# A three-stage fp32 kernel: the LayerNorm gain moved from the down weights to the centred tile, the variance root to the result, and the split of the down weights from GpSimd to ScalarE and VectorE

### What does this kernel compute?

```python
h = x @ w_in                              # 2304 x 512 @ 512 x 1024
e = np.exp(h - np.max(h, axis=-1, keepdims=True))
sm = e / (np.sum(e, axis=-1, keepdims=True) + 1e-09)
solu = h * sm
mu = np.mean(solu, axis=-1, keepdims=True)
var = np.mean((solu - mu) ** 2, axis=-1, keepdims=True)
ln = (solu - mu) / np.sqrt(var + 1e-06) * g_ln
return (ln @ w_out).astype(np.float32)    # 2304 x 1024 @ 1024 x 512
```

### What was edited?

The gain `gl` becomes a 128 x 1024 tile (the gain repeated on every partition, 512 KB), loaded by SyncE between the loads of `in2` and `out2`, with a semaphore of its own; the small load of the gain at the start is dropped. `norm` is parted in two. `centre(t)` writes `lnv` = (solu - mean) x gain in one instruction with two tensors and needs the mean alone; it stands before `xt_part(2)` for tile 0 and at the place of `norm` for the others. `finish_rstd(t)` makes the corrected root in four small instructions, into one of four columns `rstd`; for tile 0 it stands behind `row_max(1)`. `keep_y(t)` multiplies by that column. GpSimd no longer touches `out2`: `w2_part(n)` of ScalarE copies unit n into `w2out_hi`, that of VectorE subtracts into `w2out_lo` and frees the buffer. Units 0 and 1 stand before `soft(0)` and `row_max(0)`, units 2 and 3 before `variance(0)` and `row_max(1)`. `do_solu` also waits for the variance of the tile before, since it no longer follows it by way of `lnv`.

```diff
-        gl = sb("gl", [P, NC2])
+        gl = sb("gl", [P, F2])
+        rstd = sb("rstd", [P, 4])
...
-                if u >= 2:
+                if u >= UW + 2:
+                    sp.wait_ge(w2_used, u - UW - 1)
+                elif u >= 2:
                     sp.wait_ge(stage_used, u - 1)
...
                     sp.dma_start(gn[:, :], g_norm).then_inc(gains, 16)
-                    sp.dma_start(gl[:, :], g_ln).then_inc(gains, 16)
                     sp.dma_start(ident[:, :], ident_in).then_inc(ident_dma, 16)
...
-            for u in range(B - 1, len(ORDER)):
+            for u in range(B - 1, UW):
+                load_unit(u)
+            sp.dma_start(gl[:, :], g_ln).then_inc(gl_dma, 16)
+            for u in range(UW, len(ORDER)):
                 load_unit(u)
...
-                else:
-                    if n == 0:
-                        pool.wait_ge(gains, 32)
-                        pool.wait_ge(h_done, NS)
-                    split_unit(w2out_hi, w2out_lo, n, gl)
...
                     if first:
-                        pe.wait_ge(stage_used, 2 * U1 + 2 * U2)
+                        pe.wait_ge(w2_used, U2)
...
                 act.wait_ge(y_done, t + 1)
+                act.wait_ge(final_rstd, t + 1)
                 if not first:
                     act.wait_ge(out_dma[n], 8 * (t - n))
-                nc.scalar.activation(ot[n][:, :], y_ps[n], ACT.Copy).then_inc(ot_done, 1)
+                nc.scalar.activation(ot[n][:, :], y_ps[n], ACT.Copy, scale=rstd[:, t % 4:t % 4 + 1]).then_inc(ot_done, 1)
+
+            def w2_part(n):
+                u = UW + n
+                act.wait_ge(stage_in[u % 2], 16 * (u // 2 + 1))
+                if n == 0:
+                    act.wait_ge(h_done, NS)
+                nc.scalar.activation(w2out_hi[:, n * UNIT:(n + 1) * UNIT], stage[u % 2][:, :], ACT.Copy
+                                     ).then_inc(w2_hi_done, 1)
...
             nc.scalar.preload_act_table_set("natural_log_exp_and_others")
+            w2_part(0)
+            w2_part(1)
             soft(0, 0, True)
             keep_acc(NB - 1)
             xt_part(2, 0)
+            w2_part(2)
+            w2_part(3)
             variance(0, 0)
...
                 if not first:
                     dve.wait_ge(ln_done, t)
+                    dve.wait_ge(var_done, t)
...
-            def norm(t, n, first=False):
+            def centre(t, n, first=False):
+
+                dve.wait_ge(mu_done, t + 1)
+                if first:
+                    dve.wait_ge(gl_dma, 16)
+                else:
+                    dve.wait_ge(t_done, t)
+                vec.scalar_tensor_tensor(out=lnv[:, :], in0=solu[:, :], scalar=tiny[:, n, 5:6], in1=gl[:, :],
+                                         op0=ALU.add, op1=ALU.mult).then_inc(ln_done, 1)
+
+            def finish_rstd(t, n):
...
-                vec.tensor_scalar(lnv[:, :], solu[:, :], st[:, 5:6], st[:, 12:13], ALU.add, ALU.mult
-                                  ).then_inc(ln_done, 1)
+                vec.scalar_tensor_tensor(out=rstd[:, t % 4:t % 4 + 1], in0=st[:, 11:12], scalar=1.5, in1=st[:, 8:9],
+                                         op0=ALU.add, op1=ALU.mult).then_inc(final_rstd, 1)
+
+            def w2_part(n):
+                u = UW + n
+                dve.wait_ge(w2_hi_done, n + 1)
+                cols = slice(n * UNIT, (n + 1) * UNIT)
+                vec.tensor_tensor(w2out_lo[:, cols], stage[u % 2][:, :], w2out_hi[:, cols], ALU.subtract
+                                  ).then_inc(w2_used, 1)
...
             xt_part(1, 1)
+            w2_part(0)
+            w2_part(1)
             row_max(0, 0)
             keep_acc(NB - 1)
             do_solu(0, 0, True)
+            centre(0, 0, True)
             xt_part(2, 0)
-            norm(0, 0, True)
+            w2_part(2)
+            w2_part(3)
             row_max(1, 1)
+            finish_rstd(0, 0)
             do_solu(1, 1)
             lt_part(0, 0)
-            norm(1, 1)
+            centre(1, 1)
+            finish_rstd(1, 1)
...
-                    norm(t, n)
+                    centre(t, n)
+                    finish_rstd(t, n)
...
-        "g_ln": con(moe2_g_ln.reshape(NC2, P).T),
+        "g_ln": con(np.tile(moe2_g_ln.reshape(1, F2), (P, 1))),
```

More of the change, by code:

```diff
@@ L57 @@
          + [("in2", n) for n in range(U2)] + [("out2", n) for n in range(U2)])
+UW = len(ORDER) - U2
 RMS_EPS = 1e-6
@@ L146, in build @@
         gains = sem("gains")
+        gl_dma = sem("gl_dma")
+        w2_hi_done = sem("w2_hi_done")
+        w2_used = sem("w2_used")
+        final_rstd = sem("final_rstd")
         consts_set = sem("consts_set")
@@ L152, in build @@
         stage_used = sem("stage_used")
-        wscaled = sem("wscaled")
         whi = sem("whi")
@@ L195, in build @@
         out_dma = [sem(f"out_dma{n}") for n in range(2)]
-        STATS = 5
+        STATS = 4
         block = ctx.enter_context(nc.Block())
@@ L250, in _, with split_unit @@
             unit = [0]
-            def split_unit(hi, lo, n, gain=None):
+            def split_unit(hi, lo, n):
                 u = unit[0]
@@ L256, in split_unit @@
                 pool.wait_ge(stage_in[u % 2], 16 * (u // 2 + 1))
[L257 to L263, removed]
                 cols = slice(n * UNIT, (n + 1) * UNIT)
@@ L502, in keep_x @@
                 if t == 0:
-                    act.wait_ge(gains, 32)
+                    act.wait_ge(gains, 16)
                 nc.scalar.activation(X[:, :, bass.ts(t, P)], x_ps[t % 2].rearrange("p (c q) -> p c q", c=KC), ACT.Copy,
```

### What did one profiled run look like?

How to read it: one execution, slowest core, us unless ns; L and a number is a source line. 1 busy time by engine, 2 the same in 40 slices (tenths; PEclk the granted TensorE clock), 3 DMA queues, 4 the chain that set the end, 5 groups by cost and what they waited for, 6 DMA issues and landing times.

```text
span 706.5 us, 8596 instructions
## 1 busy us (share of the span) xinstructions
PE 667.8 (95%) x3480; PEld 561.0 (79%) x3480; DVE 258.2 (37%) x498; ACT 219.4 (31%) x408; POOL 92.7 (13%) x64
## 2 busy tenths in 40 slices
PE   4876689999999999999999999999899999999998
PEld 4665568888888889988888888888688888888886
DVE  0668952113211122141111412115855555555542
ACT  1423342222222223222222322223444444444432
POOL 0134992000000000000000002607400000000000
PEclk9978799999999999999999999999999999999999
DMA  8982342000000000000000000301000000000001
GB/s 302 325 300 90 119 147 63 0 1 0 1 1 0 1 0 2 1 1 0 1 0 1 1 0 1 120 0 52 10 31 16 30 16 31 15 31 16 30 16 45
DMA packets 10391, 32.07 MB, mean 45 GB/s; under 512 B 1264, under 2 KB 2416, under 8 KB 9840
## 3 DMA queue, kind: packets, MB, share of 16 engines
q1 hardware_dynamic: 10352, 31.53, 13.2%
HBM read 26.81 MB, written 4.72 MB: 45 GB/s over the span
## 4 chain that ended last, share of the span: by engine, by line
PE 88%; DVE 6%; issue 3%; DMA 2%; SPq 1%; ACT 0%; DVEq 0%
PE bank L297 23%; PE bank L299 23%; PE bank L298 23%; PE bank L428 4%; PE bank L426 4%; PE bank L427 4%; PE bank L441 2%; DMA kvt<-kv_rest 2%; PE bank L314 1%; DVE rc L680 1%; DVE ms L664 1%; PE bank L338 1%; PE bank L328 1%; DVE rsq L675 0%; SPq L216 0%
## 5 line engine op out<-in xcount | busy, mean ns | idle before, releaser
L699 DVE TENSOR_TENSOR g_lo<-gb,g_hi 128x512 fp32r<-128x512 f32 (+1 forms) x80 | 59.6, 745 | 290.8 <-ACT g_hi L520 290.8
L513 ACT ACTIVATE gb<-bank 128x512 f32<-128x512 f32 (+1 forms) x80 | 44.4, 555 | 285.3 <-PE bank L299 285.3
L297 PE MATMUL bank<-xs_hi,win_hi 128*128 128x512 f32 (+1 forms) x320 | 119.0, 372 | 0.2
L298 PE MATMUL bank<-xs_lo,win_hi 128*128 128x512 f32 (+1 forms) x320 | 118.2, 369 | 0.0
L299 PE MATMUL bank<-xs_hi,win_lo 128*128 128x512 f32 (+1 forms) x320 | 118.2, 369 | 0.0
L297 PE MATMUL bank<-g_hi,wout_hi 128*128 128x512 f32 (+1 forms) x320 | 117.8, 368 | 0.1
L298 PE MATMUL bank<-g_lo,wout_hi 128*128 128x512 f32 (+1 forms) x320 | 117.7, 368 | 0.0
L299 PE MATMUL bank<-g_hi,wout_lo 128*128 128x512 f32 (+1 forms) x320 | 117.7, 368 | 0.0
L297 PEld LDWEIGHTS bank<-xs_hi,win_hi 128*128 128x128 f32 x320 | 60.6, 190 | 11.5 <-DVE xs_lo L643 1.5
L299 PEld LDWEIGHTS bank<-xs_hi,win_lo 128*128 128x128 f32 x320 | 60.6, 189 | 10.2
L297 PEld LDWEIGHTS bank<-g_hi,wout_hi 128*128 128x128 f32 x320 | 60.3, 188 | 10.5 <-issue 0.5
(11 more groups left out here) (69 smaller groups left out, 768.3 us busy)
## 6 DMA issues: line engine op xcount, KB each, us to landing
kvt<-kv_main SPq DMA_DIRECT2D x3, 2048.0 KB, 11.4
stage<-w_in SPq DMA_DIRECT2D x12, 512.0 KB, 3.7
stage<-w_out SPq DMA_DIRECT2D x12, 512.0 KB, 3.4
qs<-qt SPq DMA_DIRECT2D x4, 1152.0 KB, 10.6
out<-ot SPq DMA_DIRECT2D x18, 256.0 KB, 2.0
kvt<-kv_main SPq DMA_DIRECT2D x4, 512.0 KB, 5.1
kvt<-kv_rest SPq DMA_DIRECT2D x3, 256.0 KB, 14.2
kvt<-kv_rest SPq DMA_DIRECT2D x4, 64.0 KB, 6.5
```

Source lines behind the costliest of these rows:

```text
L297: nc.tensor.matmul(dst, w_hi, x_hi, start=start, stop=False)
L298: nc.tensor.matmul(dst, w_hi, x_lo, start=False, stop=False)
L513: nc.scalar.activation(gb[s % 2][:, 0:n], h_ps[s % 4][:, 0:n], ACT.Mish).then_inc(g_done, 1)
L699: vec.tensor_tensor(g_lo[s % 2][:, 0:n], gb[s % 2][:, 0:n], g_hi[s % 2][:, 0:n], ALU.subtract).then_inc(glo_done, 1)
```

### What were the times without the change?

| | us |
|---|---|
| median of 3 runs | 708.89 (708.74 to 709.36) |
| profiled execution | 708.36 |
| its span, first to last instruction | 706.5 |
| TensorE busy | 667.8 |
| VectorE busy | 258.2 |
| ScalarE busy | 219.4 |
| GpSimd busy | 92.7 |

### What did the forecast say?

TensorE, with 88% of the chain of waits, was taken to bound the kernel. The hand-over's -3.84 us and the last `keep_y`'s +0.05 made -3.8, from 708.89 to 705.1 us; range 703.6 to 706.9.

### Faster or slower?

Run time went down by 0.54%.

The median of 7 runs is 704.78 us (703.68 to 707.31) against 709.36 (707.75 to 710.26) of 7 runs of the kernel before: ratio 0.9946, 95% interval 0.9925 to 0.9967. The forecast was 705.1 in a range of 703.6 to 706.9. The profiled execution took 706.55 us, its span 704.4.

A forecast was written before the change was run, and what follows sets the result against it.

The forecast's parts named there:

- Who is late at `turn(0)`: At the layer hand-over VectorE's late `lnv` stops TensorE; early centring ends at 496.31 and wins 5.01 us.
- The cover of the first two passes: Before `row_max(0)`, `w2_part(0)` and `(1)` end on VectorE at 488.2, slack 1.1 us, cost nothing.
- What is late next: VectorE's queue delays `lt_lo` to 504.67, so a new stop of 1.17 us stands before `down2(0)`.
- The clock behind the new stop: TensorE keeps full clock behind the 1.17 us stop before `down2(0)`, so no clock cost.
- rival B: TensorE's clock falls behind the new stop before `down2(0)`: +1.48 us, 706.6; chance 9%.
- The price of the old stop: At `turn(0)`, 3.53 us of waiting plus 1.48 us of lower clock behind it: 5.01 us.
- GpSimd's part: At the hand-over, GpSimd's subtraction ran beside VectorE's `xt_part(2)`, which took 2.84 us instead of 0.68.
- Small terms at the end: Behind the last matmul, the last `keep_y` costs 0 to 0.09 us more, taken as 0.05.
- rival C: At the start, the dropped load's issue counts, bringing later loads sooner: -0.71 us, 704.4; chance 8%.
- A: No second stop before `down2(0)`, as 1024-column two-tensor VectorE instructions take 0.81 us: 703.9; chance 6%.
- D: VectorE's 1024-column passes take near 2 us; new stop 3.6 us, result 707.5 or more; chance 8%.
- E: Two-tensor VectorE instructions slow at the hand-over for another reason than GpSimd, 5.1 us a pass: 724; chance 4%.

The follow-up runs named there:

- long_stop: Changed kernel with two unused 1024-column reductions added on VectorE in front of `row_max(1)`; one execution, 709.18 us.
- lt_first: Changed kernel with `lt_part(0)` moved ahead of `soft(1)` on ScalarE and `do_solu(1)` on VectorE; median 703.82 us, ratio 0.9934 to the kernel before.
- centre_only: Kernel before with only the early centring and the root applied to the result, GpSimd still splitting the down weights; median 704.92 us, ratio 0.9957.
- weights_only: Kernel before with only the down weights' split moved to ScalarE and VectorE, gain multiplied in on the way, `norm` kept; median 706.97 us, ratio 0.9976.

### Why was the prediction right, step by step?

**Who is late at `turn(0)`, and that centring early removes it: right.** Moved back by the 1.41 us, `lnv` ends at 497.77 - 1.41 = 496.36 (forecast 496.31) and `turn(0)` starts at 497.22, as forecast.

**The cover of the first two passes: right.** They end at 489.43 - 1.41 = 488.02 (forecast 488.2), and `row_max(0)` starts at 489.26.

**What is late next: right, in place and size.** `row_max(1)` ends at 500.37 (500.33), the first small instruction of `do_solu(1)` starts at 501.64 (501.61), `lt_lo` ends at 504.71 (504.67), `down2(0)` starts at 504.76 (504.72), which makes the stop 12.78 - 11.57 = 1.21 us (1.17). The one error is `centre`, 1.28 us, the upper end of the bounds, instead of 1.23; it is carried to the end, less 0.01 for each of the passes, which take 1.22. The profile by line of source:

```profile
L786 DVE SCALAR_TENSOR_TENSOR lnv<-solu,tiny,gl x18: 1274/1276/1285, 496.5 to 688.6; 128x1024 f32<-128x1024 f32 x18
...
L806 DVE TENSOR_TENSOR w2out_lo<-stage,w2out_hi x4: 1219/1220/1226, 487.1 to 499.4; 128x1024 fp32r<-128x1024 f32 x4
...
L588 ACT ACTIVATE ot<-bank,rstd x18: 672/690/691, 515.5 to 701.2; 128x512 f32<-128x512 f32 x18
```

The Trainium skill's formula (VectorE: DVE Perf Modes, The TRN2 errata) for a two-tensor fp32 operation gives an estimate of 1.22 us at 1024 columns: the trace agrees for the subtraction (1.220) and not quite for `scalar_tensor_tensor` (1.276).

**The clock behind the new stop: right.** It stayed at 1.00 in all five profiles with this hand-over; rival B did not happen. `long_stop` shows one execution in which it fell at this place, behind a stop as long as the old one.

**The price of the old stop: right mechanism, mis-sized term.** I took 3.53 + 1.48 = 5.01 us from the one execution at hand, as if both were fixed. The hand-overs of four executions, less the 11.57 without a stop, are 3.62, 5.01, 6.30 and 6.40. The first term is fixed, the second lies between 0.1 and 2.9 us. The gain at the hand-over is thus 16.90 - 12.78 = 4.1 us in the mean and 2.4 to 5.2 singly, not 3.84. That the forecast of the median fits has a share of luck in it: the profiled execution was near the middle of a term that I had not known to vary. From the execution of 15.19 the same working would have given a gain of 2.4 us, from the one of 17.97 one of 5.2. I also read GpSimd's part too small, as `xt_part(2)` alone; the sum did not use it.

**Small terms at the end.** The last `keep_y` takes 0.69 instead of 0.60 us, the upper end of the bounds, where I took 0.05 more. Two terms were missing. From `down2(0)` to the last matmul pass 194.61 us against 194.48, since the first matmul behind a stop starts slower; `lt_first` has 194.48. And the time outside the span is 706.55 - 704.4 = 2.15 us where it was 1.86; it is 2.15 to 2.24 in the profiled executions of all kernels whose down weights GpSimd does not split, 1.80 to 1.86 in those of the kernel before, and 1.87 in `centre_only`. The cause of these 0.3 us is open. From the last matmul's start to the end of the span pass 3.58 us in the mean of three profiles against 3.48 in the mean of four: 0.1 us, and the copy's 0.09 is in it. The sum over the mean hand-over is then -4.12 + 0.13 + 0.1 + 0.3 = -3.6 us. The means of all runs are 708.7 (66 runs, standard error 0.15) and 705.0 (23 runs, 0.3), a difference of 3.7 with a standard error of 0.35. So the account closes without a gain at the start. But the mean of four hand-overs has a standard error of its own, 0.65 us, and so the closing is no test of rival C: there is room for a gain there.

**The rivals.** A (two-tensor passes at 0.81 us), D (passes near 2 us) and E (slow passes for another reason) are refuted by the durations above; `centre_only` shows what slows a two-tensor VectorE instruction here, GpSimd beside it. C is open, as told. E's limit of 2.45 us a pass was summed loosely (3 x 1.24 is 3.7, not 3.8); nothing hangs on it.

### What carries over to other kernels?

Where TensorE bounds a kernel, look for the one place where its list stands still, and ask what of the late instruction's inputs it truly needs: here the mean was enough, and the root could be multiplied in at the end. Work taken over from a helper engine lands in some queue; put it behind the instruction on which the next wait hangs, not in front. Here that order made a stop of 1.2 us, and `lt_first` was without it after moving two calls. Time each half of a change alone: beside the centring, the moved split brought nothing that the runs show. And price a stop as the wait plus the clock behind it, from several executions, for what came behind it varied here between 0.1 us (no fall) and 2.9.

### What was not expected of the hardware?

Behind one and the same stop of 3.33 to 3.38 us, with the same work on either side, TensorE ran on at 2.4 GHz once and fell to 1.2 GHz three times, for so long that what takes 6.33 us in the steady part took 6.43 in the first and 7.81, 9.13 and 9.19 in the others. The stops of 1.04 and 1.05 us never brought it down (five profiles), nor did the 1.05 and 1.55 us of `weights_only`. In `long_stop` the fall came some 0.9 us after TensorE had begun to work again. The Trainium skill (TensorE: Matmul & The Clock Gate, Part 1) states that the timing of the monitor that sets TensorE's clock does not begin with the kernel's work and that the point of transition varies from run to run; the four executions agree in that the point varies; no run here shows by itself what the timing begins with.
